# Attention and two feed-forward layers on one core: value products regrouped, the decay chain split, first units on three quarters of x, blocks of 288 tokens

### Which function is being tuned?

```python
def _attn_ref(q, k, v, f):
    scores = scale * np.matmul(q, k.transpose(0, 1, 3, 2))
    cum = np.cumsum(np.log(np.clip(f, 0.0001, 1.0)), axis=-1)
    scores = np.where(causal, -1e9, scores + cum[:, :, :, None] - cum[:, :, None, :])
    attn = np.exp(scores - np.max(scores, axis=-1, keepdims=True))
    attn = attn / (np.sum(attn, axis=-1, keepdims=True) + 1e-09)
    return np.matmul(attn, v)
def _moe_ref(x, w_in, w_out, alpha):
    h = x @ w_in
    return (np.maximum(h, 0.0) + alpha * np.minimum(h, 0.0)) @ w_out
def _moe2_ref(x, w_in, w_out):
    h = x @ w_in
    return np.where(h >= 1, h, np.where(h <= -1, 0.0, (h + 1) ** 2 / 4)) @ w_out
```

### What does the change do?

Four things change, and the orders in `WHEN` and the constants below it are set anew.

- In the first eight passes (set 0) the value product is three matmuls with 64-row results (high by high, high by low, low by high), all into the same rows; ScalarE's fetch is gone there, and the join is a copy.
- `pt_hi` and `pt_lo` become two halves of one tile. Where the queries of a pass are 192 wide (the second shape of the later batches), one matmul takes both halves, into 384 columns, and the join adds a third term.
- The decay chain runs on columns 0 to 256 first, then on the rest; heads 0 and 1 take their rows from SBUF, not through DRAM.
- The first two units of block 1 both run over parts 0 to 2 of x before part 3. Blocks 3 to 8 are 288 tokens wide; 1 and 2 stay 256 and 320.

```diff
+CUM_PARTS = [(0, SPLIT_X), (SPLIT_X, S)]
+def extra(shape):
+    return shape.q1 - shape.both
...
-    [first_shape(3 * P, (0, 1, 2), (0, P, 3 * P),
+    [first_shape(3 * P, (0, 1, 2), (0, P, 3 * P), 3 * P,
...
-     last_shape(3 * P, (3, 4), (KEYS[2], KEYS[2] + KEYS[3]),
+     last_shape(3 * P, (3, 4), (KEYS[2], KEYS[2] + KEYS[3]), 3 * P,
...
+def tokens(T):
+    first, middle = (T - 1) // 2 * S, SPLIT_X if T <= 2 else S // 2
+    return (first, first + middle) if T % 2 == 1 else (first + middle, first + S)
...
-SET0_LAST = -1.733
-SET0_EVERY = 2.267
+SET0_LAST = -1.492
+SET0_EVERY = 1.927
...
-                return SPLIT_X if T % 2 == 1 else S - SPLIT_X
+                return tokens(T)[1] - tokens(T)[0]
...
+            sp.wait_ge(s_rows, 2)
             sp.wait_ge(s_cum_lo, 1)
+            for n in range(2):
+                sp.dma_start(lo[D:D + 2, n, QW:QW + SPLIT_X].bitcast(F32),
+                             cum_parts[n:n + 1, :, 0:SPLIT_X].bitcast(F32)).then_inc(s_cum_in[n], 16)
+            load_w1(0)
+            sp.wait_ge(s_cum_lo, 2)
             sp.dma_start(cum_dram, cum_parts[:, :, :].bitcast(F32)).then_inc(s_cum_st, 16)
-            load_w1(0)
             sp.dma_start(alpha_sb[:, :], alpha).then_inc(s_alpha, 16)
             sp.wait_ge(s_cum_st, 16)
-            sp.wait_ge(s_rows, 2)
-            load_cum(0)
-            load_cum(1)
...
-                    for part in (pt_hi, pt_lo):
-                        last = nc.tensor.matmul(
-                            ps_o[:, n % 2, o0:o0 + w], v_st[:, n % 2, kt, :], part[:, G % 2, at:at + w],
...
+                    if n < H:
+                        for v0, part in ((0, 0), (0, 1), (D, 0)):
+                            last = nc.tensor.matmul(ps_o[0:D, n % 2, o0:o0 + w], v_st[:, n % 2, kt, v0:v0 + D],
+                                                    pt[:, G % 2, part, at:at + w],
...
+                    if extra(shape) > 0:
+                        to = ps_o[:, n % 2, 0:2 * extra(shape)].rearrange("p (a s) -> p a s", a=2)[:, :, o0:o0 + w]
+                        last = nc.tensor.matmul(to, v_st[:, n % 2, kt, :], pt[:, G % 2, :, at:at + w],
+                                                start=kt == kts[0], stop=kt == kts[-1])
+                        continue
...
+            def first_units(step):
+                for i in range(2):
+                    if step == ("hidden", 0, 0):
+                        w_low_wait(pe, i)
+                    for k in range(*X_PARTS[step[2]]):
+                        if i == 0 and k == X_PARTS[step[2]][0]:
+                            pe.wait_ge(s_xlo[step[2]], 1)
+                        for w, x in ((w_hi, x_hi), (w_hi, x_lo), (w_lo, x_hi)):
+                            last = nc.tensor.matmul(unit_bank(1, i), w[:, i, P * k:P * k + P], x[:, k, 0:width(1)],
...
-                    dve.wait_ge(s_ocopy, n + 1)
-                    to = x_raw[D * (h % 2):D * (h % 2) + D, h // 2, 0:qw] if n < H else t
-                    nc.vector.tensor_tensor(to, ps_o[0:D, buf, 0:qw], t, ALU.add).then_inc(s_join, 1)
+                    if n < H:
+                        dve.wait_ge(s_pv, groups(n + 1))
+                        nc.vector.tensor_copy(x_raw[D * (h % 2):D * (h % 2) + D, h // 2, 0:qw],
+                                              ps_o[0:D, buf, 0:qw]).then_inc(s_join, 1)
+                        return
+                    dve.wait_ge(s_ocopy, n + 1 - H)
+                    if extra(shape) == 0:
+                        nc.vector.tensor_tensor(t, ps_o[0:D, buf, 0:qw], t, ALU.add).then_inc(s_join, 1)
+                    else:
+                        nc.vector.tensor_tensor(t, ps_o[0:D, buf, 0:qw], t, ALU.add).then_inc(s_sum, 1)
+                        dve.wait_ge(s_sum, sum(extra(shape_of(k)) > 0 for k in range(n + 1)))
+                        nc.vector.tensor_tensor(t, ps_o[0:D, buf, qw:2 * qw], t, ALU.add).then_inc(s_join, 1)
...
+            for part, (c0, c1) in enumerate(CUM_PARTS):
+                dve.wait_ge(s_log, part + 1)
+                dve.wait_ge(s_zero, 1)
+                if part > 0:
+                    dve.wait_ge(s_cum_lo, part)
+                nc.vector.tensor_tensor_scan(cum[:, 0:c1], logf[:, 0:c1], zero_row[:, 0:c1], 0.0,
+                                             ALU.add, ALU.add).then_inc(s_cum, 1)
...
```

More of the change, by code:

```diff
@@ L60, with first_shape, last_shape @@
 WIDE = BASE[-1]
[L63 to L73, removed]
+Shape = namedtuple("Shape", "tiles off q0 q1 kw first both groups")
+def first_shape(q, tiles, off, both, groups):
+    return Shape(tiles, off, 0, q, q, 0, both, groups)
+def last_shape(q, tiles, off, both, groups):
+    return Shape(tiles, off, q, S, S, 2 * q, both, groups)
+def extra(shape):
+    return shape.q1 - shape.both
 SHAPES = [
-    [first_shape(2 * P, (0, 1), (0, P),
+    [first_shape(2 * P, (0, 1), (0, P), 2 * P,
                  [[(0, 0, 0), (1, P, 2 * P)]]),
-     last_shape(2 * P, (2, 3, 4), (0, KEYS[2], KEYS[2] + KEYS[3]),
+     last_shape(2 * P, (2, 3, 4), (0, KEYS[2], KEYS[2] + KEYS[3]), S,
                 [[(0, 2 * P, 0), (3, 3 * P, S - 2 * P)],
@@ L189 @@
     {
[L190 to L193, removed]
-    },
-    {
[L196 to L200, removed]
-    },
@@ L202 @@
-    {
[L203 to L207, removed]
-    },
-    {
[L210 to L213, removed]
+        "load_qk": [-3.654], "load_cum": [-2.811], "load_v": [-1.379], "high": [-2.198], "low": [-2.53],
@@ new lines @@
+        "score": [-1.667, -1.528], "reduce": [-1.426, -1.18], "exp": [-1.047, -0.868], "v_high": [0.37],
+        "v_low": [0.136], "rden": [-0.923], "norm": [-0.637], "turn": [0.02], "evacuate": [0.359], "pt_low": [0.34],
+        "value": [0.674], "join": [0.839],
+    },
+    {
+        "load_qk": [-3.632], "load_cum": [-3.135], "load_v": [-0.494], "high": [-2.271], "low": [-1.643],
+        "score": [-1.556, -1.48, -1.08], "reduce": [-1.301, -1.198, -0.846], "exp": [-1.261, -1.099, -0.786],
+        "v_high": [0.054], "v_low": [0.389], "rden": [-0.619], "norm": [-0.348], "turn": [0, 0.05, 0.45],
+        "evacuate": [0.136, 0.307, 0.636], "pt_low": [0.378, 0.478, 0.896], "value": [0.461, 0.561, 0.961],
+        "fetch": [1.09], "join": [1.449], "store_x": [1.489],
+    },
@@ new lines @@
+    {
+        "load_qk": [-3.137], "load_cum": [-3.003], "load_v": [-0.728], "high": [-2.723], "low": [-2.035],
+        "score": [-1.78, -1.729, -1.279], "reduce": [-1.52, -1.451, -1.02], "exp": [-1.326, -1.304, -0.754],
+        "v_high": [-0.53], "v_low": [0.063], "rden": [-0.557], "norm": [-0.717], "turn": [-0.116, 0.066],
+        "evacuate": [0.125, 0.22], "pt_low": [0.493, 0.662], "value": [0.832, 0.855], "fetch": [0.785],
+        "join": [1.467], "store_x": [1.405],
+    },
+    {
+        "load_qk": [-2.868], "load_cum": [-2.692], "load_v": [-0.984], "high": [-2.993], "low": [-2.104],
+        "score": [-1.617, -1.267], "reduce": [-1.34, -0.94], "exp": [-1.176, -0.968], "v_high": [-0.889],
+        "v_low": [-0.245], "rden": [-0.717], "norm": [-0.405], "turn": [0.049, 0.099], "evacuate": [0.126, 0.167],
+        "pt_low": [0.45, 0.538], "value": [0.705, 0.995], "fetch": [1.074], "join": [1.533], "store_x": [1.614],
@@ L228 @@
 W1_BEFORE = 0.98
[L229 to L232, removed]
+W1_LAG = 0.481
+W1_AHEAD = 3.915
+W1_LATER = 0.383
+W1_LATER_EVERY = 1.461
 W1_LATER_LAG = 0.904
 ACTIVATE = 0.953
[L235 to L242, removed]
+G_HIGH = 1.573
+G_LOW = 2.236
+SUM = 0.844
+X_LOAD = (6.031, 1.93)
+X_HIGH = (5.289, 1.198)
+X_LOW = (4.4, 0.316)
+X_FIRST = ((-2.078, -2.551), (1.071, 1.118))
+Y_STORE = 1.192
 def pass_steps(n):
@@ L326, in attention_feed_forward @@
             logf = sb("logf", [NH, S], scope=early)
+            cum = sb("cum", [NH, S], scope=early)
             zero_row = sb("zero_row", [NH, S], scope=early)
@@ L353, in attention_feed_forward @@
         rden = sb("rden", [P, 2, QT])
-        pt_hi = sb("pt_hi", [P, 2, 512], F32R)
-        pt_lo = sb("pt_lo", [P, 2, 512], F32R)
+        pt = sb("pt", [P, 2, 2, 512], F32R)
         x_head = sb("x_head", [D, 2, QW])
@@ L379, in attention_feed_forward @@
         s_pv, s_ocopy, s_join = sem("value_done"), sem("o_lo_copied"), sem("x_head_ready")
+        s_sum = sem("o_hi_added")
         s_xst = [sem(f"x_head_stored{h}") for h in range(H)]
@@ L468, in load_x1 @@
                     sp.wait_ge(s_xst[h], 16 * (T - 1))
-                t0 = (T - 1) // 2 * S + (SPLIT_X if T % 2 == 0 else 0)
+                t0 = tokens(T)[0]
                 sp.dma_start(x_raw[:, k0:k1, 0:width(T)], x_dram[:, k0:k1, t0:t0 + width(T)]).then_inc(s_x_in[part], 16)
@@ L601, in value @@
                     w, o0 = shape.q1 - q0, q0 - shape.q0
-                    for part in (pt_hi, pt_lo):
-                        last = nc.tensor.matmul(
-                            ps_o[:, n % 2, o0:o0 + w], v_st[:, n % 2, kt, :], part[:, G % 2, at:at + w],
```

(44 more changed lines are left out.)

### What does the profiler show before the change?

How to read it: one execution, slowest core, us unless ns; L and a number is a source line. 1 busy time by engine, 2 the same in 40 slices (tenths; PEclk the granted TensorE clock), 3 DMA queues, 4 the chain that set the end, 5 groups by cost and what they waited for, 6 DMA issues and landing times.

```text
span 1043.3 us, 17719 instructions
## 1 busy us (share of the span) xinstructions
PE 1008.8 (97%) x6353; PEld 926.0 (89%) x6353; DVE 561.7 (54%) x1433; ACT 487.2 (47%) x1118; POOL 556.2 (53%) x540
## 2 busy tenths in 40 slices
PE   3589999999999999999999999999999999999998
PEld 2479999999999999999999998888888888888898
DVE  5687765665565566556555346552534425253344
ACT  6767865655665565665555233431313213131222
POOL 5668876676775776776676435722304213231322
PEclk9999999999999999999999999999999999999999
DMA  5552232332232332322321244002001101100010
GB/s 178 188 169 83 79 99 65 88 93 78 71 103 63 90 97 72 111 58 68 111 72 38 70 162 187 1 1 81 1 1 41 40 0 38 42 0 0 20 41 22
DMA packets 41534, 73.58 MB, mean 71 GB/s; under 512 B 4400, under 2 KB 24944, under 8 KB 41456
## 3 DMA queue, kind: packets, MB, share of 16 engines
q1 hardware_dynamic: 41456, 72.57, 22.6%
HBM read 58.78 MB, written 13.78 MB: 70 GB/s over the span
## 4 chain that ended last, share of the span: by engine, by line
PE 93%; DVE 3%; ACT 1%; issue 1%; DMA 0%; POOL 0%; SPq 0%; ACTq 0%; DVEq 0%
PE ps_u L638 29%; PE ps_u L624 29%; PE ps_s L638 10%; PE ps_s L624 10%; PE ps_o L603 6%; PE ps_t L590 5%; PE ps_s L575 3%; PE ps_s L577 3%; DVE w_lo L870 1%; DVE pt_lo L816 1%; DMA w_raw<-w 0%; DVE rden L810 0%; ACT x_head L705 0%; DVE x_raw L823 0%; ACT w_hi L734 0%
## 5 line engine op out<-in xcount | busy, mean ns | idle before, releaser
L956 POOL TENSOR_TENSOR g_lo<-g_tmp,g_hi 128x256 fp32r<-128x256 f32 (+2 forms) x208 | 200.5, 966 | 339.5 <-ACT g_hi L725 339.0
L624 PE MATMUL ps_u<-x_hi,w_hi 128*128 128x256 f32 (+2 forms) x672 | 216.3, 322 | 1.1 <-POOL x_lo L946 0.7
L638 PE MATMUL ps_u<-g_hi,w_hi 128*128 128x256 f32 (+2 forms) x672 | 214.3, 319 | 0.0
L624 PE MATMUL ps_u<-x_hi,w_lo 128*128 128x256 f32 (+2 forms) x672 | 212.7, 317 | 0.0
L624 PE MATMUL ps_u<-x_lo,w_hi 128*128 128x256 f32 (+2 forms) x672 | 212.3, 316 | 0.0
L638 PE MATMUL ps_u<-g_hi,w_lo 128*128 128x256 f32 (+2 forms) x672 | 211.4, 315 | 0.0
L638 PE MATMUL ps_u<-g_lo,w_hi 128*128 128x256 f32 (+2 forms) x672 | 210.5, 313 | 0.0
L730 ACT ACTIVATE g_tmp<-g_tmp,half_col 128x512 f32<-128x512 f32 (+1 forms) x80 | 54.6, 682 | 284.5 <-DVE g_tmp L841 284.5
L939 POOL TENSOR_TENSOR prob<-prob,rden 128x576 f32<-128x576 f32 (+4 forms) x160 | 127.0, 820 | 63.0 <-DVE rden L812 63.0
L725 ACT ACTIVATE g_hi<-g_tmp 128x256 fp32r<-128x256 f32 (+2 forms) x208 | 102.3, 493 | 78.2 <-DVE g_tmp L832 73.1
L624 PEld LDWEIGHTS ps_u<-x_hi,w_hi 128*128 128x128 f32 x672 | 128.0, 190 | 8.6 <-POOL x_lo L946 1.2
(11 more groups left out here) (75 smaller groups left out, 1863.7 us busy)
## 6 DMA issues: line engine op xcount, KB each, us to landing
qk_raw<-qk SPq DMA_DIRECT2D x48, 384.0 KB, 3.4
w_raw<-w SPq DMA_DIRECT2D x32, 512.0 KB, 5.6
v_raw<-v SPq DMA_DIRECT2D x32, 160.0 KB, 2.3
y<-y_sum SPq DMA_DIRECT2D x4, 1024.0 KB, 4.5
qk_raw<-qk SPq DMA_DIRECT2D x8, 448.0 KB, 3.4
x_raw<-y_scratch SPq DMA_DIRECT2D x4, 768.0 KB, 4.5
y_scratch<-y_sum SPq DMA_DIRECT2D x4, 640.0 KB, 4.4
v_raw<-v SPq DMA_DIRECT2D x24, 96.0 KB, 2.0
```

The source lines that it names most:

```text
L624: last = nc.tensor.matmul(unit_bank(T, u), w[:, fc, P * k:P * k + P], x[:, k, 0:n], start=(k == 0 and x is xh and w is w_hi), stop=(k == K ...
L638: last = nc.tensor.matmul(unit_bank(T, u), w[:, fc, DM + P * m:DM + P * m + P], x[:, c, 0:n], start=(c == 0 and w is w_hi and x is gh), st ...
L956: nc.gpsimd.tensor_tensor(gl[:, fc % HALF, 0:w], gt[:, fc % RING, 0:w], gh[:, fc % HALF, 0:w].bitcast(F32), ALU.subtract).then_inc(s_glo, 1)
```

### What were the times without the change?

| what | value |
|---|---|
| median of 3 runs | 1043.96 us (1043.39 to 1044.11) |
| profiled execution, its time | 1045.08 us |
| its span in the profile | 1043.3 us |
| TensorE matmul busy | 1008.8 us (97%), 6353 matmuls |
| VectorE, ScalarE, GpSimd busy | 561.7, 487.2, 556.2 us |
| chain that ended last, share of TensorE | 93% |
| start of the first three matmuls after x's last quarter | 53.59 us |

### What happened to the run time?

The edit saved 0.67% of the run time.

The changed kernel takes 1036.99 us, the median of four runs (1034.70 to 1037.34), against 1044.03 us for the kernel before (1043.39 to 1044.18): 7.0 us less, a ratio of 0.9933 with a 95% interval of 0.9916 to 0.9949.

The account below looks back on a forecast made before the run. It took TensorE's own work as the bound after the first eight head passes and chains as the bound at the start: 1044 less 6.5 (merged value product) less 2.5 (start) gives 1035 us, range 1028 to 1041.

Parts of the forecast that it names:

- Main cause: In 24 passes of sets 3, 5 and 7, the merged value product saves 0.27 us a pass, 6.5 us in all.
- The 288-token blocks: In blocks 3 to 8, matmul cost is straight in the columns, so 288-token blocks change nothing by themselves.
- The new orders: The moved orders got no gain in the sum; they appeared only as a possible cause of TensorE waits.
- The decay chain: At the start, scanning 256 of 576 columns first and two heads skipping the DRAM round trip save about 1.4 us.
- The eight passes of the first set: The 0.39 us fetch leaves the chain, six narrower matmuls add about 0.3: 0.1 us a pass, 0.8 in all.
- The first units: In block 1, eighteen instead of nine matmuls can run before the last quarter of x, saving about 1 us.
- The start as a whole: Of 3.2 us gained at the start, 2.5 count, as VectorE and ScalarE set the pace again just after.
- The way to be slower: First layer: moved orders make TensorE wait in every block, some 1.5 us in each of eight, 1047 us; slower 0.07.

### Why was the prediction right, and which of its terms were not?

The forecast was 1035 us with a range of 1028 to 1041; the kernel took 1036.99. The direction and its main cause were right. That the sum came so near is in part luck: the terms of the start were wrong one by one, and gains that the forecast had put at nothing made up for the loss.

**Main cause.** The kernel is 7.0 us faster mainly because the high and low halves of a 192-column value product now share one matmul, in 24 passes on an engine that is busy 349.50 of 350 us there. Put alone on the kernel before, that part took it from 1043.99 to 1038.79 us, 5.2 us; with that part alone taken out, the changed kernel took 1042.47 us, 5.5 us more. The forecast priced it at 6.5 us, from 0.27 us a pass. The trace has the 0.27 to the digit (1.08 to 0.81 us). Blocks 3 to 8 fell by 5.5 us with this part alone and rose by 7.4 with it taken out, the forecast's 6.5 between them. The saving comes from narrow matmuls that cost more for each column: four of 192 columns took 0.43 us, 0.107 each, and six, two of them of only 64 columns, took 0.65, 0.108 each, while two of 384 took 0.35.

**The 288-token blocks: priced at nothing.** The step said that the cost is straight in the columns, so that two of 288 cost what one of 256 and one of 320 did. It nearly is, but two widths always lie on a line, and the 0.107 us at 192 columns beside 0.120 at 256 and 0.147 at 320 showed it bent: a matmul of 288 took 0.132 us, and the mean of the two is 0.133. With 256 and 320 put back alone, blocks 3 to 8 took 406.68 us instead of 404.17, so 2.5 us of the trace's gain is theirs. The medians of whole runs differ by only 0.5 us, less than their spread, so the size rests on the traces.

**The new orders: priced at nothing.** Of the 10.2 us of blocks 3 to 8 the merged product gives 5.5 and the widths 2.5. The other 2.3 us lie between two kernels that both have the merged product and widths of 256 and 320, one with the old orders (408.95 us) and one with the new (406.68). In the first TensorE stood 1.2 us there, in the second not at all; the rest is open, and no run changed the orders alone.

**The decay chain: priced at 1.4 us, and 0.1 us arrived.** The split itself is worth what was said: with the chain in one part block 1 started 1.4 us later. What the step left out is that the loads around it moved too. Two loads from SBUF, 1.44 us of issue, now stand ahead of the first weight chunk, and the second chunk is issued at 11.57 us instead of 9.84. ScalarE waits for it with the next head's copies behind, and the first value product begins at 19.61 us, against 19.73 before. That these loads are the reason is read from the traces; no run put them back.

**The eight passes of the first set: priced at 0.8 us, 2.5 us arrived.** From the first value product to the eighth went 30.25 us before (19.73 to 49.98) and 27.74 after (19.61 to 47.35). The two added matmuls cost 0.1 us (1.10 to 1.21), not the 0.3 that was assumed, and the fetch of 0.39 us left the chain whole: five of the seven steps from one pass to the next are 0.3 us shorter, 1.5 us in all. The first step is 0.2 us longer. The last is 1.2 us shorter (4.51 to 3.30) for another reason that the chain shows: before, two copies for the next set stood on ScalarE in the chain ahead of the last pass, and in the new order they do not. No run changed either alone. Together they are the 2.5 us by which block 1 starts earlier, so the forecast's 2.5 us for the start came out by other sizes than its own.

**The first units: priced at 1 us of gain, and they cost 4.1.** This step failed in its sign. It counted the matmuls that TensorE may run before the last quarter of x, and not who waits for a finished unit. With the first two units run plainly one after the other, the kernel took 1032.88 us. In the changed kernel the first unit is finished only at 53.97 us, so VectorE idles 5.07 us, its row maxima come late, and TensorE stands 3.02 us for them instead of 0.26. In the profiled execution it then runs the stretch from 56 to 64 us at a granted clock of 0.57 instead of 1.00. Over the whole of block 1 TensorE stands 1.8 us more than with plain units, and the same 654 matmuls take 2.4 us more, at a clock of 0.95 instead of 0.98. The second part varies: the kernel with only the merged product taken out has the same first units, kept a clock of 1.00 from 56 to 64 us, and over block 1 stood 2.5 us more than the plain one, with matmuls 1.1 us slower. There was little to fill besides: TensorE had stood 0.50 us for the last quarter of x, and in the new kernel with plain units it did not wait for it at all. Filling TensorE's idle time with half-finished work moved the finish of the first piece back, and that piece was what VectorE's order hung on.

**The start as a whole.** The forecast counted 2.5 us from the start for the end of the kernel. Block 1 did begin 2.5 us earlier but took 5.4 us longer. The first units explain 4.2 of these (95.79 us without them, 99.97 with them). Of the remaining 1.2 us the trace shows one candidate, a low part of the weights that takes 4.50 us on VectorE where the like one took 1.51 before, with TensorE waiting 1.87 us behind it. With plain first units both are still there (4.51 and 1.85 us), and TensorE still stands 7.9 us in block 1, against 5.0 before, of which a faster pace of its matmuls gives 1.7 us back. Nothing was changed to test the candidate. So the start and block 1 together cost 2.9 us where 2.5 us of gain were forecast, and the 4.8 us that widths and orders brought in blocks 3 to 8, by the traces, is what kept the total inside the range.

**The way to be slower** that the forecast named, TensorE waiting for VectorE or ScalarE in every block, came true in block 1 alone, which took 5.4 us more. In blocks 3 to 8 TensorE stayed full, busy 403.67 of 404.17 us.

### What carries over to other kernels?

On a full matmul engine, look for neighbours with the same weights whose columns each lie under the shortest time of one matmul, and give them one instruction; the saving can be read off the chain before anything is built. When work is split to fill a wait, ask which consumer waits for the first whole piece, and in what order that consumer does its work. A head start in the opening phase is only worth what the next phase passes on: compare the starts of the stages, not the first event.

### What did the runs show of the hardware?

**VectorE can stand for several GpSimd instructions in a row.** The low part of a weight chunk, a subtraction of two SBUF operands, takes 1.22 us on VectorE when undisturbed, and 5.33 to 5.35 us at one place in block 1 of both kernels. VectorE's timeline of the changed kernel:

```profile
70.22 5.35 DVE L923 TENSOR_TENSOR w_lo<-w_raw,w_hi 128x1024 fp32r<-128x1024 f32 x1
```

and GpSimd's of the same kernel, which has no gap in this time:

```profile
70.03 0.87 POOL L991 TENSOR_TENSOR v_st<-v_raw,v_st 128x320 fp32r<-128x320 f32 x1
70.87 0.73 POOL L1014 TENSOR_TENSOR g_lo<-g_tmp,g_hi 128x256 fp32r<-128x256 f32 x1
71.56 2.92 POOL L997 TENSOR_TENSOR prob<-prob,rden 128x384 f32<-128x384 f32 x3
```

The last of them ends at 74.48 us and the subtraction 1.09 us later, at 75.57. In the kernel before, GpSimd's like row of instructions ended at 74.08 us and the subtraction at 75.17, again 1.09 later. "SBUF — State Buffer" of the Trainium skill, in "Who interferes with whom", says that a VectorE instruction with two SBUF inputs contends with a GpSimd instruction that reads SBUF, for ports that only one of them holds at a time. These traces agree, and show that the wait can span five instructions of GpSimd. It need not: at another place in block 1 of the kernel before, the like subtraction took 1.51 us, and the GpSimd instructions beside it 3.92 us instead of 2.93. All this is read from the two traces, and no run took GpSimd's work away to prove it.

**After a wait of TensorE its clock can be lower, and need not be.** After the 3.02 us stand in the changed kernel the score matmuls of 288 columns took 0.44 us instead of 0.29, and the granted clock from 56 to 64 us was 0.57. After a stand of 3.03 us at the same place, in the kernel with only the merged product taken out, they took 0.29 us, and the clock of this stretch was 1.00. Where the clock falls, a gap in the records is not the whole price: in block 1 of the changed kernel the waits cost 1.8 us more than with plain first units, and slower matmuls 2.4.
